# Pooled sums of q and k in an attention, mixer and expert kernel: from one VectorE reduce each to two levels of GpSimd additions

## The edit

`pooled_inputs` moves from VectorE's block to GpSimd's, at the same place in the order: between `normalize_probs` and `pooled_values` of the round. Two `tensor_reduce` over groups of four become four `tensor_tensor` additions: positions 0, 1 plus positions 2, 3 of each group into a new tile `qk_half`, then its two columns into `qd` or `kd`. `qk_half` has one buffer. Nothing else differs.

```diff
--- before.py
+++ after.py
@@ -240,7 +240,7 @@
         (wc1h, wc1l), at_free = place(
             at_w1, ("wc1h", [P, MT, CH], F32R), ("wc1l", [P, MT, CH], F32R))
 
-        (q_in, k_in, v_rows, qd, kd, vhalf, lmask, s_loc, m_loc, sum_loc, r_loc,
+        (q_in, k_in, v_rows, qd, kd, qk_half, vhalf, lmask, s_loc, m_loc, sum_loc, r_loc,
          nm, sum_pool, r_pool, p_loc, p_pool, v_win, pT_loc, vd, pT_pool, up, x_nat,
          wt1h, wt1l, wt2h, wt2l, xh, xl, h1h, h1l), end = place(
             at_free,
@@ -248,6 +248,7 @@
             ("q_in", [P, NR, S], F32), ("k_in", [P, NR, S + 2 * REACH], F32),
             ("v_rows", [QD, 2, 2, FACTOR, P], F32),
             ("qd", [P, 2, SD], F32), ("kd", [P, 2, SD], F32),
+            ("qk_half", [P, 2, SD, 2], F32),
             ("vhalf", [QD, 2, 2, P], F32), ("lmask", [P, 9, WIN], F32),
             ("s_loc", [P, 2, 9, WIN], F32),
             ("m_loc", [P, 2, 9], F32), ("sum_loc", [P, 2, 9], F32), ("r_loc", [P, 2, 9], F32),
@@ -368,6 +369,7 @@
         ot_ready = [sem("ot_ready_a"), sem("ot_ready_b")]
         ol_last = [sem("ol_last_a"), sem("ol_last_b")]
 
+        qk_halved = sem("qk_halved")
         loc_p, v_half, v_pooled, w_rest = sem("loc_p"), sem("v_half"), sem("v_pooled"), sem("w_rest")
         xs_rest, v_zeroed, e_consts = sem("xs_rest"), sem("v_zeroed"), sem("e_consts")
         tri_zeroed = sem("tri_zeroed")
@@ -943,17 +945,7 @@
         def _(dve):
             for x in ATTENTION + CHANNEL + EXPERTS:
                 kind, *at = x
-                if kind == "pooled_inputs":
-                    n, = at
-                    i, j = n % NR, n % 2
-                    dve.wait_ge(qk_landed[i], 32 * (n // NR + 1))
-                    if n > 1:
-                        dve.wait_ge(pool_scored, n - 1)
-                    dve.tensor_reduce(qd[:, j, :], q_in[:, i, :].rearrange("p (a f) -> p a f", f=FACTOR),
-                                      AX.X, ALU.add)
-                    dve.tensor_reduce(kd[:, j, :], k_in[:, i, REACH:REACH + S].rearrange(
-                        "p (a f) -> p a f", f=FACTOR), AX.X, ALU.add).then_inc(qk_pooled, 1)
-                elif kind == "consts":
+                if kind == "consts":
                     dve.wait_ge(consts_landed, 32)
                     dve.tensor_copy(ident16[:, :], ident[:, :])
                     dve.tensor_copy(causal16[:, :], causal[:, :]).then_inc(consts_made, 1)
@@ -1187,7 +1179,24 @@
             pool.memset(p_loc[:, :, :, :], 0.0)
             for x in ATTENTION + CHANNEL + EXPERTS:
                 kind, *at = x
-                if kind == "pooled_values":
+                if kind == "pooled_inputs":
+                    n, = at
+                    i, j = n % NR, n % 2
+                    qs = q_in[:, i, :].rearrange("p (a f) -> p a f", f=FACTOR)
+                    ks = k_in[:, i, REACH:REACH + S].rearrange("p (a f) -> p a f", f=FACTOR)
+                    if n:
+                        pool.wait_ge(qk_pooled, n)
+                    pool.wait_ge(qk_landed[i], 32 * (n // NR + 1))
+                    pool.tensor_tensor(qk_half[:, 0, :, :], qs[:, :, 0:2], qs[:, :, 2:4], ALU.add)
+                    pool.tensor_tensor(qk_half[:, 1, :, :], ks[:, :, 0:2], ks[:, :, 2:4],
+                                       ALU.add).then_inc(qk_halved, 1)
+                    if n > 1:
+                        pool.wait_ge(pool_scored, n - 1)
+                    pool.wait_ge(qk_halved, n + 1)
+                    pool.tensor_tensor(qd[:, j, :], qk_half[:, 0, :, 0], qk_half[:, 0, :, 1], ALU.add)
+                    pool.tensor_tensor(kd[:, j, :], qk_half[:, 1, :, 0], qk_half[:, 1, :, 1],
+                                       ALU.add).then_inc(qk_pooled, 1)
+                elif kind == "pooled_values":
                     n, = at
                     i, src = n % NR, v_rows[:, n % 2, :, :, :]
                     pool.wait_ge(rows_landed[n % 2], 32 * (n // 2 + 1))
```

## What the kernel has to compute

```python
def _attn_ref(q, k, v):                       # (4, 8, 576, 64) each
    factor, Sd, scale = 4, S // 4, 1.0 / np.sqrt(D)
    q_d = q.reshape(B, H, Sd, factor, D).mean(axis=3)
    k_d = k.reshape(B, H, Sd, factor, D).mean(axis=3)
    v_d = v.reshape(B, H, Sd, factor, D).mean(axis=3)
    out_up = np.repeat(sm_attn(q_d, k_d, v_d), factor, axis=2)
    mask = np.abs(pos[:, None] - pos[None, :]) < factor
    out_local = softmax(np.where(mask, scale * q @ k.T, -1e9)) @ v
    return out_up + out_local
# x = attention, heads side by side: (4, 576, 512)
# mixer:   u = x + (relu(x.T @ w_tok1) @ w_tok2).T;  u + relu(u @ w_ch1) @ w_ch2
# experts: per token the two best of four; sum of weight * causal_attention_e(x) @ wo[e]
```

## Baseline

| | |
|---|---|
| median of the timed runs | 800.6 us |
| the profiled execution's own time | 806.49 us |
| its span in the profile | 804.5 us |
| PE busy (matmuls) | 755.9 us, 94% |
| VectorE (DVE) busy | 372.0 us, 46%, 866 instructions |
| ScalarE (ACT) busy | 271.7 us, 34% |
| GpSimd (POOL) busy | 124.3 us, 15%, 140 instructions |
| chain that ended last | PE 80%, DVE 10%, ACT 3%, issue 3%, DMA 2%, SPq 1%, POOL 1% |

### One profiled run, no edit

The page is one execution under the profiler, slowest core; times in us unless marked ns, Lnnn a source line. Parts: engine busy times, 40 slices in busy tenths (PEclk is TensorE's granted clock), DMA queues, the critical chain, the costliest instruction groups (busy, mean ns, idle before and its releaser), DMA issues.

```text
span 804.5 us, 17507 instructions
## 1 busy us (share of the span) xinstructions
PE 755.9 (94%) x7392; PEld 680.3 (85%) x7392; DVE 372.0 (46%) x866; ACT 271.7 (34%) x808; POOL 124.3 (15%) x140
## 2 busy tenths in 40 slices
PE   3777988979999999999999999999999999999997
PEld 2666877868999999999999999988788788788776
DVE  5877586864452312131213212625545645644542
ACT  1654453454340302020112111124454445444441
POOL 3553233320020000000000000540200300200000
PEclk9667899979999999999999999999799999999997
DMA  8564352320220000000000000300000100100011
GB/s 232 165 196 144 85 162 83 120 65 2 80 78 2 1 1 2 1 1 1 1 1 2 1 1 1 106 1 2 1 1 2 54 7 1 41 20 1 15 47 59
DMA packets 34926, 35.83 MB, mean 45 GB/s; under 512 B 2656, under 2 KB 24352, under 8 KB 34848
## 3 DMA queue, kind: packets, MB, share of 16 engines
q1 hardware_dynamic: 34848, 34.72, 14.1%
HBM read 29.99 MB, written 4.72 MB: 43 GB/s over the span
## 4 chain that ended last, share of the span: by engine, by line
PE 80%; DVE 10%; ACT 3%; issue 3%; DMA 2%; SPq 1%; POOL 1%; DVEq 0%; ACTq 0%; POOLq 0%
PE psum L462 72%; PE psum L710 3%; PE psum L589 1%; DVE s_loc L979 1%; PE psum L549 1%; DVE nmx L1139 1%; PE psum L558 1%; DVE m_loc L977 1%; DVE xl L1028 1%; PE psum L602 1%; DVE s_loc L972 1%; ACT p_e L909 1%; DVE U L1018 1%; DVE nm L985 1%; SPq L417 1%
## 5 line engine op out<-in xcount | busy, mean ns | idle before, releaser
L857 ACT ACTIVATE hh<-psum 128x288 fp32r<-128x288 f32 x96 | 39.4, 410 | 243.1 <-PE psum L462 243.1
L462 PE MATMUL psum<-hh,wc2h 128*128 128x288 f32 x384 | 114.1, 297 | 0.5 <-POOL wc2l L1217 0.5
L462 PE MATMUL psum<-uh,wc1h 128*128 128x288 f32 x384 | 113.5, 296 | 0.0
L462 PE MATMUL psum<-hl,wc2h 128*128 128x288 f32 x384 | 113.3, 295 | 0.0
L462 PE MATMUL psum<-uh,wc1l 128*128 128x288 f32 x384 | 113.1, 294 | 0.0
L462 PE MATMUL psum<-ul,wc1h 128*128 128x288 f32 x384 | 113.0, 294 | 0.0
L462 PE MATMUL psum<-hh,wc2l 128*128 128x288 f32 x384 | 112.9, 294 | 0.0
L1061 DVE SCALAR_TENSOR_TENSOR hl<-psum,hh 128x288 fp32r<-128x288 f32 x96 | 43.9, 457 | 109.3 <-ACT hh L857 109.3
L909 ACT ACTIVATE p_e<-psum,nmx 128x128 f32<-128x128 f32 (+4 forms) x80 | 45.5, 569 | 93.3 <-DVE nmx L1139 93.3
L462 PEld LDWEIGHTS psum<-hh,wc2h 128*128 128x128 f32 x384 | 71.9, 187 | 1.5 <-issue 1.2
L462 PEld LDWEIGHTS psum<-hh,wc2l 128*128 128x128 f32 x384 | 72.3, 188 | 0.0
(11 more groups left out here) (159 smaller groups left out, 1722.5 us busy)
## 6 DMA issues: line engine op xcount, KB each, us to landing
v_win<-v SPq DMA_DIRECT2D x64, 80.0 KB
k_in<-kT SPq DMA_DIRECT2D x16, 291.0 KB, 4.1
q_in<-qT SPq DMA_DIRECT2D x16, 288.0 KB, 3.1
v_rows<-v SPq DMA_DIRECT2D x32, 144.0 KB
out<-outs SPq DMA_DIRECT2D x16, 256.0 KB, 2.0
wc1l_raw<-w_ch SPq DMA_DIRECT2D x12, 256.0 KB, 3.4
wc2l_raw<-w_ch SPq DMA_DIRECT2D x12, 256.0 KB, 4.0
wpl_raw<-w_proj SPq DMA_DIRECT2D x4, 386.0 KB, 4.8
```

Of the source, the lines that this page charges most:

```text
L462: return pe.matmul(o, lhsT, rhs, start=first, stop=last, skip_group_check=True)
L857: act.activation(hh[:, m, :], psum[:, ch_bank(x), 0:HALF], ACT.Relu).then_inc(hh_ready, 1)
```

## Measured

The edit cost 0.93% of the run time.

| | before | after |
|---|---|---|
| median of the timed runs | 803.76 us (31 runs, 800.14 to 811.72) | 812.97 us (32 runs, 806.53 to 822.27) |
| the profiled execution's own time | 806.49 us | 815.67 us |
| span in the profile | 804.5 us | 813.9 us |
| VectorE busy | 372.0 us | 360.2 us |
| GpSimd busy | 124.3 us | 156.8 us |

The changed kernel is slower: the ratio is 1.0093, with a 95% interval of 1.0071 to 1.0115. That is 7.5 us on 803.76 (5.7 to 9.2). The ratio leaves out six executions of the changed kernel in the slower state, over 1.5% above its fastest, which the medians of the table hold: these lie 9.2 us apart, and 8.7 us without the six (812.43 us). VectorE's busy time fell by 11.8 us, although the two reduces that left had taken 11.9 and 11.7 us in the trace of before: half of the saving came back as longer instructions.

A forecast was written before the change was run, and what follows sets the result against it. Only the attention, the first 200 us, was to change, bound by a chain of waits hopping between PE, VectorE and ScalarE. Minus 2.5, plus 1, plus 3, plus 2.5 gave about 4 us slower: 804.5 us, range 797 to 812.

The forecast's parts named there:

- Only the first units have the reduces on the path: Attention: of some 24 us taken off VectorE, 2 to 3 us lie on the chain; in steady units they fill waits.
- The rival: Attention: VectorE, 80% busy, paces the units; the freed 1.5 us shorten a third of them fully, leaving about 796 us.
- The additions take 2.6 us, 2.7 with waits, and kd is just in time in a steady unit: GpSimd in attention: four additions cost 43 us over 16 units; kd ready at 147.0, wanted by PE at 147.73.
- PE starts 1.2 us later: First attention unit: PE starts about 1.2 us later; counted as plus 1 in the sum.
- vhalf and the loads behind it come late, 2 to 4 us: Behind the additions: vhalf and SyncE's next loads move by 2.7 us; 2 to 4 us for the start, plus 3 summed.
- VectorE is held by GpSimd's longer activity, in four to six more units, 2.5 us in the sum: Attention: the p_pool product, 0.75 us alone, 1.52 beside a GpSimd addition, meets one more often: 3 to 4 us, 2.5 summed.

The follow-up runs named there:

- their partner: Kernel before, reduces on VectorE, with zero fills for vhalf, vd and the weights' subtractions on GpSimd, and without the 1e-9 addition: 800.41 us, ratio 0.9939.

## Afterwards

### Why the prediction was right in its direction and range, and where it missed

The main cause of the measured loss is the time of the four GpSimd additions themselves, some 2.25 us per unit by which GpSimd's further work comes later. With the sums of q and k left out on both engines the kernel took 800.47 us; with the additions made, but into tiles that PE does not read, it took 814.35 us, 13.9 us more. They cost in two ways. What stands behind them comes late. And GpSimd's work now stands where VectorE normalises the pooled probabilities: VectorE is held there until GpSimd's instructions end, and its five instructions that can be held took 41.6 us over the attention instead of 33.6. In a pair of kernels in which nearly all of GpSimd's attention work was turned into fills of about the same length, which read nothing, and in which VectorE's small addition was left out, VectorE was hardly held, and the moved sums still cost 4.0 us by the medians (804.37 against 800.41 us) and 6.0 us by the ratios (1.0014 against 0.9939), where the change itself cost 8.7 and 7.5 us. So the lateness is worth some 4.0 to 6.0 us, and the holds the rest, 1.5 to 4.7 us, which by the ratios is not clear of noise.

- *The time.* Forecast was 804.5 us from a base of 800.6, within 797 to 812, about 4 us slower. Measured was a ratio of 1.0093, which on that base is 808.0 us: slower, as forecast, and 7.5 us instead of 4.
- *Only the first units have the reduces on the path, worth 2 to 3 us; in the later units they fill waits.* With the sums of q and k left out altogether, and PE's wait for them, the kernel was 1.5 us faster by the medians (ratio 0.9972, 0.9938 to 1.0006). That fits the small term. The rival, that VectorE's load paces the units and its relief leaves about 796 us, falls with the same run, whose gain is 5.0 us at most; its premise, VectorE 80% busy in this stage, was too high as well: 134.1 of 194.6 us, 69%, though many stretches of 8 us in the middle reach 80%. The small worth holds only without the additions. With GpSimd's additions made beside VectorE's reduces the kernel had a ratio of 1.0192, and without the reduces, as changed, 1.0093: there the relief was worth some 8 us.
- *The additions take 2.6 us, 2.7 with waits, and kd is just in time in a steady unit.* They took 0.67 us each for 288 elements and 0.43 us for 144, about 2.25 us in all. kd was in time from the eighth unit on. In the first seven PE waited, 16.2 us in all against 8.8 before, and this looked like the cause in the list of waits. It was not: with that wait taken away the kernel took 814.35 us, 12 us above the one before. PE lost more than it gained: the p_pool products then took 24.4 us on VectorE instead of 16.4, PE waited 12.5 us for them instead of 3.3, and the loads of q and k waited 24.0 us for the additions instead of 12.4.
- *PE starts 1.2 us later.* It started 0.67 us later (its first pooled score at 6.64 us instead of 5.97).
- *vhalf and the loads behind it come late, 2 to 4 us.* With the reads taken away on GpSimd, what is left of the change is 4.0 us by the medians, 6.0 us by the ratios, and 1.7 us in the attention of one trace each. This counts every delay together, kd's too, and the change's gain on VectorE. For the same things the forecast had 1.5 us (minus 2.5, plus 1, plus 3). So this part was forecast too small by the timed runs; which of its terms was, no run separates.
- *VectorE is held by GpSimd's longer activity, in four to six more units, 2.5 us in the sum.* This step was mis-sized in VectorE's time. The forecast counted the p_pool product alone. That one was held in 6 units instead of 2 and grew by 2.8 us, as forecast; but the addition of 1e-9 just ahead of it, 4 elements wide and 0.16 us long, was held in 9 units and grew by 6.3 us, the larger part, and it was not in the forecast at all. Together 9.1 us of VectorE's time in the trace, of which 1.5 to 4.7 us show in the time of the kernel. That total may well be the forecast 2.5 us, but it is made up otherwise.

Open is the exact split. The runs give GpSimd's later work 4.0 to 6.0 us of the loss with an uncertainty of about 2 to 4 us, the traces of the attention only 1.7. The fills also took away holds that the kernel before has already, so their partner became faster as well (0.9939), and the two effects need not add up.

Open too is what TensorE's clock adds to the difference of the traces. The attention closes 11.5 us later in the trace of the changed kernel, yet PE was idle in it for 38.5 us, and for 38.4 us before: it is PE's busy time that grew, from 156.2 to 167.6 us. The mean granted clock of the attention was not lower, 0.90 after and 0.84 before. But it fell at other places: before mostly from 24 to 64 us, after to 0.50 from 120 to 128 us, where PE was busy throughout (8.0 of 8 us), and the 40 matmuls of 288 columns on `wt2h` and `h1h` took 14.5 us in all instead of 13.5. How much of the 11.5 us comes from where the low stretches fell was not separated; the 7.5 us of the timed runs rest on many executions of either kernel.

### What to carry to other kernels

Moving work from VectorE to GpSimd was paid for twice here: with GpSimd's own time, and with everything on VectorE that needs SBUF beside it, down to the smallest `tensor_scalar`, and including the work behind the moved one that now stands elsewhere. Before such a move, lay GpSimd's row of the timeline over VectorE's, shift it by the added length, and count the instructions with two SBUF inputs and the small `tensor_scalar` that come to stand beside a reading GpSimd instruction; each can wait for several of them in a row (3.24 us for a product of 0.75 us, over three). A wait that grows in the list of waits is no cause until a run without it is faster.

### What the runs showed of the hardware that was not expected

- A hold shows as a longer instruction and in no wait of VectorE: a product of 0.75 us took up to 3.79 us, and an addition of 4 elements up to 1.2 us, both in the kernel in which PE did not wait for kd, with idle time before them of 0.6 us over 16 products. It shows in the waits of the engine behind, 12.5 us of PE for these products.
- Fills, which read nothing, left VectorE's instructions with two SBUF inputs alone (0.75 to 0.76 us for a product beside them), but not every small `tensor_scalar`: one of 4 elements took 0.60 us instead of 0.17, until the fill beside it had ended.
- GpSimd's two-input additions cost by form, not by count alone: on 128 partitions 288 elements read as pairs out of every four took 0.67 us and 144 took 0.43, about 1.7 ns an element; on 72 partitions 256 and 512 elements of the sums of v took 0.73 and 1.29 us, about 2.2 ns an element. The estimate from the latter was 0.35 us too long for the four.
- From the first `ul` on, where the instructions are the same in all kernels, the spans took between 606.4 and 610.5 us in eight traces. Low granted clock in the attention lay in different slices each time; behind it all eight have a low slice at the same place, and two of them, that of the kernel before among them, another at the very end. A difference of 4 us between two single profiles outside the changed stage can't be laid to the change.
